# Gate rows in pieces over the rounds of a recurrent mixer, and finer first pieces of the mixture behind it

**Profiler page.** How to read it: one execution, slowest core, us unless ns; L and a number is a source line. 1 busy time by engine, 2 the same in 40 slices (tenths; PEclk the granted TensorE clock), 3 DMA queues, 4 the chain that set the end, 5 groups by cost and what they waited for, 6 DMA issues and landing times.

```text
span 339.1 us, 6687 instructions
## 1 busy us (share of the span) xinstructions
PE 317.7 (94%) x2674; PEld 274.5 (81%) x2674; DVE 179.6 (53%) x344; ACT 138.3 (41%) x288; POOL 95.4 (28%) x108
## 2 busy tenths in 40 slices
PE   4659988998899998999999999999999999999995
PEld 4637766776764435999999999999999999999995
DVE  7996867766443217645353444354454454453533
ACT  5455464464221235444444354344344344322230
POOL 5376666551000005013424113324113334100000
PEclk9957999999999999999999999999999999999999
DMA  6999999989998999940000000000000000001102
GB/s 150 310 295 254 297 286 262 298 248 298 299 284 265 301 332 319 314 131 0 2 0 2 0 3 1 0 2 0 2 0 2 0 0 2 0 22 58 56 23 79
DMA packets 20887, 44.06 MB, mean 130 GB/s; under 512 B 1736, under 2 KB 15752, under 8 KB 20376
## 3 DMA queue, kind: packets, MB, share of 16 engines
q1 hardware_dynamic: 19880, 37.05, 37.9%
q10 hardware_dynamic: 976, 6.59, 6.4%
HBM read 41.67 MB, written 1.97 MB: 129 GB/s over the span
## 4 chain that ended last, share of the span: by engine, by line
PE 71%; DVE 3%; issue 1%; ACT 1%; DVEq 0%; ACTq 0%
PE psum L1183 17%; PE psum L1184 17%; PE psum L1185 16%; PE psum L1168 7%; PE psum L1099 3%; PE psum L1121 3%; PE psum L926 2%; PE psum L1154 1%; PE psum L1156 1%; PE psum L1074 1%; PE psum L1113 1%; DVE c_t L844 1%; PE psum L1159 0%; DVE x_s L760 0%; DVE x_s L755 0%
## 5 line engine op out<-in xcount | busy, mean ns | idle before, releaser
L903 DVE SCALAR_TENSOR_TENSOR h_lo<-psum,h_hi 128x512 fp32r<-128x512 f32 x96 | 66.3, 691 | 104.2 <-ACT h_hi L629 104.2
L1183 PE MATMUL psum<-w_hi,h_hi 128*128 128x320 f32 x384 | 119.9, 312 | 1.2 <-DVE h_lo L903 1.2
L1184 PE MATMUL psum<-w_lo,h_hi 128*128 128x320 f32 x384 | 119.1, 310 | 0.0
L1185 PE MATMUL psum<-w_hi,h_lo 128*128 128x320 f32 x384 | 118.4, 308 | 0.0
L629 ACT ACTIVATE h_hi<-psum 128x512 fp32r<-128x512 f32 x96 | 57.4, 598 | 115.6 <-PE psum L1168 115.6
L1183 PEld LDWEIGHTS psum<-w_hi,h_hi 128*128 128x128 f32 x384 | 72.2, 188 | 4.1 <-DVE h_lo L903 3.8
L1184 PEld LDWEIGHTS psum<-w_lo,h_hi 128*128 128x128 f32 x384 | 72.4, 188 | 3.7
L1185 PEld LDWEIGHTS psum<-w_hi,h_lo 128*128 128x128 f32 x384 | 72.5, 189 | 0.0
L1168 PE MATMUL psum<-c_t,g_mix 128*128 128x512 f32 x96 | 37.8, 396 | 0.3 <-DVE g_mix L872 0.3
L466 POOL TENSOR_TENSOR w_lo<-ring,w_hi 128x320 fp32r<-128x320 f32 x24 | 21.1, 880 | 50.5 <-ACT w_hi L608 50.5
L460 POOL TENSOR_TENSOR w_lo<-ring,w_hi 128x512 fp32r<-128x512 f32 x12 | 15.4, 1303 | 62.3 <-ACT w_hi L585 62.3
(11 more groups left out here) (151 smaller groups left out, 372.0 us busy)
## 6 DMA issues: line engine op xcount, KB each, us to landing
ring<-in_w2a SPq DMA_DIRECT2D x12, 640.0 KB, 18.8
ring<-in_w1a SPq DMA_DIRECT2D x6, 1024.0 KB, 21.3
ring<-in_w2b SPq DMA_DIRECT2D x8, 640.0 KB, 11.7
ring<-in_w1b SPq DMA_DIRECT2D x4, 1024.0 KB, 10.2
nat_s<-in_nat ACTq DMA_DIRECT2D x4, 968.0 KB, 10.4
qk_s<-in_qk_t ACTq DMA_DIRECT2D x8, 320.0 KB
late<-in_w2a SPq DMA_DIRECT2D x4, 640.0 KB, 14.5
late<-in_w1a SPq DMA_DIRECT2D x2, 1024.0 KB, 14.7
```

What stands on the lines that cost most here:

```text
L903: dve.scalar_tensor_tensor(out=h_lo[:, i % HB], in0=bank[i % 2][:], scalar=0.0, in1=h_hi[:, i % HB], op0=ALU.max, op1=ALU.subtract)\
L1183: pe.matmul(o, hi, w2_hi[:, f, :], start=(f == 0), stop=False)
L1184: pe.matmul(o, hi, w2_lo[:, f, :], start=False, stop=False)
L1185: ins = pe.matmul(o, lo, w2_hi[:, f, :], start=False, stop=(f == FT - 1))
```

**Starting point.**

| what | before |
|---|---|
| profiled execution, its own time | 340.86 us |
| span of that execution | 339.1 us |
| PE busy | 317.7 us (94%) |
| DVE busy | 179.6 us (53%) |
| ACT busy | 138.3 us (41%) |
| POOL busy | 95.4 us (28%) |
| DMA | 44.06 MB, 20887 packets |

**Task.**

```python
# mixer, per batch and head, over the 768 steps
m_new  = maximum(f_gate[t] + m, i_gate[t])
f_stab = exp(f_gate[t] + m - m_new)
i_stab = exp(i_gate[t] - m_new)
C = f_stab * C + i_stab * outer(v, k)
n = f_stab * n + i_stab * k
y[t] = sigmoid(o_gate[t]) * (C @ q) / maximum(abs(n . q), 1)
# first mixture, x is 1536 x 320, 8 experts with 4 slots each
logits = x @ phi
d = softmax over the rows of logits;   c = softmax over its columns
slot_out[e] = maximum((d.T @ x)[e] @ w1[e], 0) @ w2[e]
x = c @ slot_out
# second mixture, 4 experts, each on all 1536 rows
out += p[:, e] * (maximum(x @ w1[e], 0) @ w2[e])
```

**Modification.** VectorE's gates come in four parts (0 to 127, 128 to 255, 256 to 511, 512 to 767). The first two are computed ahead of the rounds, the others in steps after rounds 0, 1, 2, 3 and 5 and ahead of round 7. GpSimd spreads the rows of round `hf + 1` behind the `kw_s` of round `hf`; before, it spread those of `hf + 2` ahead of that `kw_s`. Some clearing moves to GpSimd or ahead of the gates, and the last chunk loads no `k`. There are more filler matmuls (`warm`) in rounds 0 and 1. In the second mixture the first `g_mix` half is handled as 128 and 384 columns, the first `h_lo` as two halves, and the second half of the product comes behind the first layer's first matmul. The loads of the first mixture's `w2` read rows of 2,560 bytes instead of 1,280, and the transposes of `hid` take every second column to match.

```diff
-        part = [slice(0, P), slice(P, 2 * P), slice(2 * P, S)]
-        part_of = lambda c: min(c, 2)
+        part = [slice(0, P), slice(P, 2 * P), slice(2 * P, 4 * P), slice(4 * P, S)]
+        part_of = lambda c: (0, 1, 2, 2, 3, 3)[c]
+        wide = lambda p: part[p].stop - part[p].start
...
             def load_naturals(eng, c):
...
-            eng.dma_start(nat_s[c % 2][:], nat[c]).then_inc(nat_in[c % 2], 16)
+            first = 0 if c < NC - 1 else BH * D
+            eng.dma_start(nat_s[c % 2][:, first:], nat[c, :, first:]).then_inc(nat_in[c % 2], 16)
...
             def load_w2_half(n, u):
...
+                if n < E1:
+                    rows = rows.rearrange("(j p t) d -> p j (t d)", p=P, t=2)
+                    tiles = tiles.rearrange("p (j t) d -> p j (t d)", t=2)
...
         # GpSimd
+            pool.memset(u_s[64:96], 0.0).then_inc(u_zero, 1)
+            pool.memset(g_r[0:32].bitcast(F32), 0.0).then_inc(u_zero, 1)
...
-                if hf + 2 < NHF:
-                    spread_rows(hf + 2)
                 if c < NC - 1:
                     if b == 0:
                         nat_here(pool, c)
...
                         pool.tensor_tensor(kw_s[:, b, a], k_nat(c, b, a),
...
+                if 1 <= hf < NHF - 1:
+                    spread_rows(hf + 1)
...
         # ScalarE
+            act.activation(const_s[64:P, 2 * P:2 * P + 10], const_s[0:64, 2 * P:2 * P + 10], ACT.Copy)\
+                .then_inc(const_two, 1)
...
                     if hf == 0:
                         gates_high(1)
-                        parities(2)
-                    if hf == 1:
-                        gates_high(2)
+                        parities(2, NC)
...
+                if hf in (2, 6):
+                    gates_high(hf // 4 + 2)
...
-            for f in range(3):
-                w2_high(0, f)
-            g_high(0, 0)
+            w2_high(0, 0)
+            g_first_high(0)
+            w2_high(0, 1)
+            g_first_high(1)
+            w2_high(0, 2)
...
         # VectorE
             def maxima(p):
+                n = wide(p)
+                if p:
+                    link(dve.tensor_copy(m_s[:, 0:1], m_s[:, wide(p - 1):wide(p - 1) + 1]))
+                link(dve.tensor_tensor_scan(m_s[:, 1:n + 1], f_in[:, part[p]], i_in[:, part[p]],
+                                            m_s[:, 0:1] if p else GBIG, ALU.add, ALU.max))
+                dve.tensor_tensor(i_in[:, part[p]], i_in[:, part[p]], m_s[:, 1:n + 1], ALU.subtract)\
                     .then_inc(i_ready, 1)
...
             def gate_sums(p):
+                n = wide(p)
+                link(dve.tensor_tensor(g_s[:, 0:n], f_in[:, part[p]], m_s[:, 0:n], ALU.add))
+                link(dve.tensor_tensor(g_s[:, 0:n], g_s[:, 0:n], m_s[:, 1:n + 1], ALU.subtract))
...
+                for t in range(0, n, P):
+                    ins = dve.tensor_tensor_scan(g_cum[:, t:t + P], ones[:], g_s[:, t:t + P], 0.0,
+                                                 ALU.mult, ALU.add)
...
             maxima(1)
-            forget_gates(1)
             gate_sums(1)
-            key_gates(1)
-            dve.memset(st_b[32:64, :], 0.0)
-            dve.memset(out_b[32:64, :], 0.0).then_inc(out_cleared, 1)
-            maxima(2)
...
             for i in range(NHF + 2):
+                if i == 7:
+                    gates_low(3)
                 if 2 <= i < NHF:
                     query_decays(i)
...
                 if i == 0:
                     gates_low(1)
-                    keys_low(1)
-                    forget_gates(2)
-                    gate_sums(2)
-                    key_gates(2)
-                if i == 1:
+                if i == 2:
                     gates_low(2)
-                    keys_low(2)
+                if i in (0, 3):
+                    maxima(i // 3 + 2)
+                if i in (1, 5):
+                    gate_sums(i // 4 + 2)
...
+            g_first_low(0)
+            g_first_low(1)
+            w2_low(0)
+            w2_low(1)
             for i in range(NST + 1):
...
+                    for cols in (slice(0, 256), slice(256, 512)) if i == 0 else (slice(0, 512),):
+                        dve.scalar_tensor_tensor(out=h_lo[:, i % HB, cols], in0=bank[i % 2][:, cols], scalar=0.0,
+                                                 in1=h_hi[:, i % HB, cols], op0=ALU.max, op1=ALU.subtract)\
+                            .then_inc(lo_ready, 1)
...
         # TensorE
                 if i < 2:
-                    warm(4)
+                    warm(6 + 6 * i)
...
-                    ins = pe.transpose(hidt_b[e % 2][:, P * u:P * u + P], hid[:, e % 2, P * u:P * u + P], ident)
+                    ins = pe.transpose(hidt_b[e % 2][:, P * u:P * u + P], hid[:, e % 2, u:2 * P:2], ident)
...
             pe.wait_ge(ct_ready, NB)
+            warm(2, bank[5])
+            first_layer(0)
             slots_by_w1(0, 1)
-            first_layer(0)
```

More of the change, by code:

```diff
@@ L86, in mixture_kernel @@
         pr_s = sb(att, "pr_s", [P, 2, 4, P])
[L88 to L95, removed]
         e_t = sb(att, "e_t", [P, 4, P])
@@ L102, in mixture_kernel @@
         l_max = sb(att, "l_max", [P, NL])
+        with ExitStack() as gt:
+            kept_x = sb(gt, "kept_x", [P, 5, DM])
+            g_cum = sb(gt, "g_cum", [16, 2 * P])
+            ones = sb(gt, "ones", [16, P])
+            m_s = sb(gt, "m_s", [16, 2 * P + 1])
+            fi = sb(gt, "fi", [16, 2, S])
         x_s = sb(att, "x_s", [P, NT, DM])
@@ L136, in mixture_kernel @@
         u_ready = sem("u_ready")
+        u_zero = sem("u_zero")
         ident_in = sem("ident_in")
@@ L238, in mixture_kernel @@
         d_q = num_t[:, 0:3, :]
+        u_s = l_q[:, NL - 2:NL, :].rearrange("p q t -> p (q t)")
+        g_s = st_tmp[0:16].rearrange("p h d -> p (h d)")[:, 0:2 * P]
         token = lambda hf: (hf % 2) * NC + hf // 2
@@ L358, in load_w2_half @@
                 t0 = FT // 2 * u
-                sp.dma_start(w2_of(n)[:, t0:t0 + FT // 2],
-                             w2[P * t0:P * (t0 + FT // 2)].rearrange("(t p) d -> p t d", p=P))\
-                    .then_inc(w2_in[place(n)[0]], 16)
+                rows, tiles = w2[P * t0:P * (t0 + FT // 2)], w2_of(n)[:, t0:t0 + FT // 2]
+                if n < E1:
+                    rows = rows.rearrange("(j p t) d -> p j (t d)", p=P, t=2)
+                    tiles = tiles.rearrange("p (j t) d -> p j (t d)", t=2)
+                else:
+                    rows = rows.rearrange("(t p) d -> p t d", p=P)
+                sp.dma_start(tiles, rows).then_inc(w2_in[place(n)[0]], 16)
             def load_w2(n):
@@ L411, in _ @@
                 pool.memset(qk_s[slot][32:64, 0], 0.0).then_inc(pool_zero, 1)
+            pool.memset(u_s[64:96], 0.0).then_inc(u_zero, 1)
+            pool.memset(g_r[0:32].bitcast(F32), 0.0).then_inc(u_zero, 1)
             pool.wait_ge(pool_zero, 2)
+            pool.wait_ge(u_zero, 2)
             pool.wait_ge(const_two, 1)
@@ L421, in spread_rows @@
                 c, b = hf // 2, hf % 2
-                if b == 0 and c < 3:
-                    pool.wait_ge(g_done, c + 1)
+                if b == 0:
+                    pool.wait_ge(g_done, part_of(c) + 1)
                 if hf >= 2:
@@ L478, in _, with parities @@
             act.wait_ge(const_in, 16)
-            def parities(p):
-                n = part[p].stop - part[p].start
-                act.activation(gu[0:64, :, part[p]], mark[0:64].unsqueeze(2).to_broadcast([64, 2, n]),
+            act.activation(const_s[64:P, 2 * P:2 * P + 10], const_s[0:64, 2 * P:2 * P + 10], ACT.Copy)\
+                .then_inc(const_two, 1)
+            def parities(p0, p1):
+                n = P * (p1 - p0)
+                act.activation(gu[0:64, :, P * p0:P * p1], mark[0:64].unsqueeze(2).to_broadcast([64, 2, n]),
                                ACT.Copy).then_inc(gu_marks, 1)
@@ L485, in gates_high @@
                 act.wait_ge(gcum_ready, p + 1)
-                act.activation(g_r[0:16, part[p]], g_cum[:, part[p]], ACT.Copy).then_inc(gr_hi, 1)
+                if p == 0:
+                    act.wait_ge(u_zero, 2)
+                act.activation(g_r[0:16, part[p]], g_cum[:, 0:wide(p)], ACT.Copy).then_inc(gr_hi, 1)
                 act.wait_ge(u_ready, p + 1)
                 for a in range(2):
-                    act.activation(gu[64:96, a, part[p]], u_s[64:96, part[p]], ACT.Copy,
+                    act.activation(gu[64:96, a, part[p]], u_s[64:96, 0:wide(p)], ACT.Copy,
                                    scale=mark[64:96, a:a + 1]).then_inc(gu_hi, 1)
-            parities(0)
+            parities(0, 1)
             act.activation(g_x[32:64].rearrange("p b r t -> p (b r) t"),
@@ L496, in _ @@
             gates_high(0)
-            parities(1)
+            parities(1, 2)
             act.activation(marks[0:64], const_s[0:64, 2 * P + 10:CONST], ACT.Copy).then_inc(marks_ready, 1)
@@ L530, in _ @@
                         gates_high(1)
-                        parities(2)
```

(92 more changed lines are left out.)

**Predicted.** The prediction took the first 40 us to be bound by mixer rounds chained through four engines, none full. Its terms, -6.0 + 2.2 + 1.1 - 0.3 = -3.0 us, gave 338.0 us, between 334.8 and 341.6.

**After the run.** The edit cost 1.7% of the run time.

The changed kernel takes 347.69 us (median of four runs, 346.37 to 349.75) where the kernel before took 341.10 us (four runs). The ratio is 1.0174, with a 95% interval of 1.0127 to 1.0221: slower by 1.7%, and outside the predicted range.

The account below looks back on a forecast made before the run.

Parts of the forecast that it names:

- The gain in the first rounds: Rounds 1 and 2: 512-column gates and splits leave the path, winning 6.0 of the 8.0 us beyond two rounds like round 3.
- The part given back: Later rounds: 2.2 us for gate pieces on VectorE plus 1.1 us for rows behind key weights that wait for a load.
- 2.2 us for gate pieces in later rounds: Rounds 3, 5 and 7, VectorE nearly the limit: pieces of some 1.5 to 2 us, partly in idle time, cost 2.2 us.
- 1.1 us for rows that wait behind the load: Odd rounds: rows stand behind key weights waiting for a load that takes 10.4 us to land; charged 1.1 us.
- the way that the prediction named to a slower kernel: Even rounds wait some 2 us for loads in four chunks, beside VectorE's 2.2 us; ends near 345 us; over 1% slower: 0.12.
- The second mixture: Second mixture: a chain of small splits gets shorter, with other splits queued between; 0.3 us of gain.
- the larger rows move nothing on the path: Larger rows of the first mixture's weights were read as moving nothing on the path; no time was counted.
- the sum itself: Whole kernel: 6.0 us won, 2.2 and 1.1 us given back, 0.3 us won in the second mixture; -3.0 us in all.

**Why the prediction was wrong.**

**The main cause is TensorE's clock.** The changed kernel ran at half clock in three places, for 6.8, 3.4 and 13.7 us. With filler products of constants in the three idle gaps ahead of them, and nothing else mended, the clock stayed full and the time went from 347.69 to 341.19 us. The slowdown against the kernel before is 6.6 us; 6.5 us of it went with the half clock. The Trainium skill, on the page "TensorE: Matmul & The Clock Gate", section "What's actually happening", says that the array runs at 1.2 GHz when it has been idle and at 2.4 GHz when busy; the trace agrees with the two levels, since eight products of constants took 2.07 us in the low stretch and 1.16 us in the kernel before. That a busy engine is at the higher level is not borne out in the longest fall: half clock lasted 13.7 us there, and TensorE was busy for 16.39 of the 18 us around it.

**The gain in the first rounds was right.** The prediction let the change win 6.0 us in rounds 1 and 2 by taking the 512-column gates out of VectorE's way. Round 3 opened 6.2 us earlier. With the change's fillers alone put into the kernel before, round 3 opened at 31.28 instead of 30.41 us, and the time was unchanged at 340.99 us: the fillers do not make the gain. The clock there is ruled out up to 25 us, where TensorE waited 4.61 us for work behind the 512-column splits; behind that the clock was low with and without these fillers.

**The part given back was about right in sum, but not in how it came about.** The prediction charged 2.2 us for gate pieces in later rounds and 1.1 us for rows that wait behind the load, 3.3 us together. At full clock the lead fell from 6.2 us (the changed kernel without fillers, when round 3 opened) to 0.4 us at the last turn of `x`. Some 2.0 us of that are fillers that ran too long in rounds 3, 7 and 11, which leaves about 3.8 us; this is an estimate from rows, since no kernel with shorter fillers was run. The 2.2 us were not tested alone. The 1.1 us are not borne out: spreading the rows ahead of the key weights took TensorE's waits of 0.32 and 1.01 us away, and the kernel took 343.46 us, not less. Nor did GpSimd wait for a load in the changed kernel's rounds. The waits view of after has, for the mask that opens its work in each round (total us, times, longest us):

```profile
POOL d_s L447 <- ACT d_s L536: 32.8, 12, 4.6
```

The key weights began as soon as the mask was done, in every round, and the view has no wait for a load. So the way that the prediction named to a slower kernel, waits for the load that add up to 345 us, was the wrong mechanism.

**The second mixture was slightly wrong.** Instead of 0.3 us won, 0.3 us were lost: from the last turn of `x` to the first matmul of the second layer it took 44.69 us before, 45.03 us after and 45.00 us with all fillers. The shorter splits won 0.1 us (4.75 us before and 4.68 us after, from the first matmul that makes `g_mix`). The stretch with the transposes of `hid`, which now take every second column, lost 0.4 us. From its start to the next matmul such a pair of transposes mostly took 0.37 us before and 0.44 us after, and the eight pairs add up to the 0.4 us. The prediction held that the larger rows move nothing on the path and left these transposes out. That they are the reason is worked out from rows, not tested alone.

**The step that failed is the sum itself, which had no term for the clock.** It ran "-6.0 + 2.2 + 1.1 - 0.3 = -3.0 us". Its terms were off by about 0.9 us in all (0.2 us better in the first, some 0.5 us worse in the part given back, 0.6 us worse in the last, the overlong fillers left aside); the clock that it left out cost 6.5 us. The page before already showed a granted clock of 5 and 7 tenths in two slices, so the mixer was known to lose its clock in places, and the prediction priced every wait at its own length.

**What set off the longest fall is shown for one place.** GpSimd's spreading of rows for round 11 moved from round 9 into round 10, where it began 0.03 us ahead of VectorE's product `q_e`; that took 1.55 instead of 0.69 us, TensorE's idle time in round 11 went from 0.67 to 1.54 us, and 13.7 us at half clock followed. With only that spreading moved back, `q_e` took 0.69 us, the idle time was 0.67 us and the stretch 12.94 instead of 19.25 us, at full clock. The kernel as a whole then took 345.37 us, since rounds 3 and 7 kept their falls. The Trainium skill, page "GPSIMD Engine Reference", section "Specifications", says that GpSimd shares its memory interface with VectorE and contends with VectorE instructions that read two SBUF inputs; `q_e` is such an instruction, and the two times agree. Which of the two paid went by which began first: in the kernel before `q_e` began 0.09 us ahead of a spreading and kept its 0.69 us, and the spreading took 1.51 instead of 1.03 us.

What stays open: what lengthened the gap of round 7, why the half clock lasted 13.7 us behind one gap and 3.4 to 6.8 us behind others, and why the old order on GpSimd made the kernel with all fillers slower.

**What to carry to other kernels.**

A wait on TensorE can cost more than its length: here 0.87 us more idle time in round 11 went with a stretch that was 6.0 us longer. Before moving work, look at the granted clock slice by slice, find the gaps ahead of each low stretch, and ask which gaps the move lengthens. When a change that wins time early ends slower, line up the same instruction in both traces stage by stage; the stage in which the lead drops names the cause, and fillers in its gap test for the clock, if they are cut to the gap: here some ran 0.4 to 0.9 us too long and took that from the lead. Moving work on one engine also moves what it collides with: the same product on VectorE took 0.69 or 1.55 us beside the same work on GpSimd, by which of the two began first.

**What was not expected of the hardware.**

- Idle gaps of TensorE of 1.54, 1.81, 1.85, 2.12 and 2.40 us stood ahead of falls to half clock, while gaps of 0.67 and 1.03 us in like places of the kernel before were followed by none. The length of a gap alone does not decide it: idle times of 1.43 and 1.53 us ahead of round 0, in the changed kernel and in the one with fillers in round 11 alone, were followed by full clock up to 24 us, and the latter kernel's clock fell at 41.4 us where no idle time in the 3 us before was over 0.59 us (TensorE was busy for 2.30 of these 3 us). In the longest fall the engine stayed at half clock although it was busy for 16.39 of 18 us.
- In 19 runs of the kernel before on one chip the time went with the mean granted clock: 340.45 to 341.58 us at 0.978 to 0.980, and 342.61 to 344.50 us at 0.968 to 0.970. With all fillers and the old order on GpSimd it did not: ten runs took 341.38 to 345.38 us at 0.984 to 1.000.
- A sum over 128 columns on VectorE took 0.41 us alone; two of them took 1.44 us in stretches where GpSimd worked beside them, nearly as long as one over 512 columns, 1.54 us, also beside GpSimd.
- A `q_e` product and a spreading that ran side by side did not share the loss. In the kernel before and the changed one, the one that began 0.03 us or more ahead kept its time or nearly (0.69 to 0.84 us on VectorE, 1.03 us on GpSimd), and the other grew (to 1.48 to 1.51 us on GpSimd, and to 1.01 to 1.55 us on VectorE).
